# Two expert units fetch their token columns by a transposing transfer of their own, and the first weight's low part moves to VectorE

## The edit

Item 0 is split wholly on VectorE, its first half in four pieces and its second half in one, in the last head, and GpSimd no longer splits any of it. The windows of units 1 and 2 are filled by transposing transfers of their own 512 rows (`bring`), straight into the window, and ScalarE no longer copies them. The three transposing transfers that fill `xT` (`bring_all`) are issued later: the first after the load of item 4, the others after the load of item 5. In the position chain on VectorE the write of the width table comes five operations later, and two reciprocals become one.

```diff
@@ SP queue
-            sp.wait_ge(scattered, 16 * TT)
-            parts = xs.bitcast(BF16)
-            for c in range(ROUNDS):
-                tokens = slice(c * GROUP, (c + 1) * GROUP)
-                sp.dma_start_transpose(xT_parts.rearrange("p a j c -> p (a j) c")[:, :, tokens], parts[tokens, 0:2 * DM])\
-                    .then_inc(columns_in[c], 16)
             sp.wait_ge(table_ready, 1)
...
+            begin = [sp.value_load(table[0:1, T_START + u:T_START + u + 1], min_val=0, max_val=NTOK - WMAX)
+                     for u in range(1, 3)]
+            sp.wait_ge(scattered, 16 * TT)
+            rows_parts = xs.bitcast(BF16)
+
+            def bring(u):
+
+                to = window[u % 2][:, :, :, :].rearrange("p a j c -> p (a j) c")
+                sp.dma_start_transpose(to, rows_parts[bass.ds(begin[u - 1], WMAX), 0:2 * DM]).then_inc(brought[u % 2], 16)
+
+            def bring_all(c):
+                tokens = slice(c * GROUP, (c + 1) * GROUP)
+                sp.dma_start_transpose(xT_parts.rearrange("p a j c -> p (a j) c")[:, :, tokens], rows_parts[tokens, 0:2 * DM])\
+                    .then_inc(columns_in[c], 16)
+
+            bring(1)
+            sp.wait_ge(h_ready, KF)
+            bring(2)
             for k in range(RING, 2 * BLOCKS):
                 slot_free(k)
...
+                if k == RING:
+                    bring_all(0)
+                if k == RING + 1:
+                    bring_all(1)
+                    bring_all(2)
@@ TensorE, hidden(u, f)
-                    if u:
-                        pe.wait_ge(staged[u % 2], (u + 1) // 2)
+                    if u > 2:
+                        pe.wait_ge(staged[u % 2], (u + 1) // 2 - 1)
+                    elif u:
+                        pe.wait_ge(brought[u % 2], 16)
...
+                elif u == 0 and f == KF // 2:
+                    pe.wait_ge(second_half, 1)
@@ ScalarE, stage and its calls
-                    for c in range(2 if u == 1 else ROUNDS):
+                    for c in range(ROUNDS):
                         act.wait_ge(columns_in[c], 16)
...
-            stage(1, slice(0, 2 * KD))
             take_output_block(0)
             take_start(2)
             for f in range(KF):
                 take_hidden(1, f)
-                if f in STAGE_AT:
-                    i = STAGE_AT.index(f)
-                    stage(2, slice(3 * i, min(3 * i + 3, 2 * KD)))
@@ VectorE
+            def second_split():
+
+                halves = [x.rearrange("p (j n) -> p j n", j=KD)[:, :, F // 2:F] for x in (low[0][:, :], ring[0][:, :], upper[0][:, :, 1])]
+                V.tensor_tensor(halves[0], halves[1], halves[2], ALU.subtract).then_inc(second_half, 1)
...
                 if h == NH - 1:
-                    first_split(2)
+                    for j in range(KD):
+                        first_split(j)
+                    second_split()
...
-            first_split(3)
...
-            V.tensor_scalar(table[0:1, T_COUNT:T_COUNT + E], count[0:1, :], float(WMAX), float(WMIN), ALU.min, ALU.max)\
-                .then_inc(width_ready, 1)
             own.link(V.tensor_scalar(extra[:, :], count[:, :], -float(WMAX), 0.0, ALU.add, ALU.max))
...
             own.link(V.tensor_scalar(jump[:, :], jump[:, :], over_sum[:, E:E + 1], float(NTOK), ALU.subtract, ALU.add))
+            V.tensor_scalar(table[0:1, T_COUNT:T_COUNT + E], count[0:1, :], float(WMAX), float(WMIN), ALU.min, ALU.max)\
+                .then_inc(width_ready, 1)
...
-            for b in range(BATCH):
-                V.reciprocal(rows_out[:, b * T:(b + 1) * T, DM], pick[:, b * T:(b + 1) * T]).then_inc(gate_ready, 1)
+            V.reciprocal(rows_out[:, :, DM], pick[:, :]).then_inc(gate_ready, 1)
@@ GpSimd
-                if h == NH - 2:
-                    first_split(0)
                 for t in range(DVE_TILE + 1, T):
                     low_part(h, t)
-                    if h == NH - 2 and t == DVE_TILE + 1:
-                        first_split(1)
...
-            split_half(0, 1)
             for k in range(1, 2 * BLOCKS):
```

More of the change, by code:

```diff
@@ L53 @@
 GWORDS = 2 * KD * GC
-STAGE_AT = [1, 3, 5]
 EARLY_WIDTHS = 5
@@ L391, in build @@
         w_split = sem("w_split")
+        second_half = sem("second_half")
         first_parts = sem("first_parts")
@@ L397, in build @@
         wo_rest = sem("wo_rest")
+        brought = [sem(f"brought_{x}") for x in ("even", "odd")]
         staged = [sem(f"staged_{x}") for x in ("even", "odd")]
@@ L584, in _ @@
                 if n == 1:
-                    sp.wait_ge(staged[(BLOCKS - 1) % 2], BLOCKS // 2)
+                    sp.wait_ge(staged[(BLOCKS - 1) % 2], BLOCKS // 2 - 1)
                     sp.dma_start(wo[:, :, :], w_out.rearrange("(j p) n -> p j n", p=P)).then_inc(wo_loaded, 16)
@@ L807, in hidden @@
                     pe.wait_ge(first_parts, KD)
+                elif u == 0 and f == KF // 2:
+                    pe.wait_ge(second_half, 1)
                 elif f % (KF // 2) == 0:
-                    pe.wait_ge(w_split, 2 * k + f // (KF // 2))
+                    pe.wait_ge(w_split, 2 * k - 1 + f // (KF // 2))
                 if m >= 4:
@@ L829, in outputs @@
                     if c % (KD // 2) == 0:
-                        pe.wait_ge(w_split, 2 * k + c // (KD // 2))
+                        pe.wait_ge(w_split, 2 * k - 1 + c // (KD // 2))
                     if u:
@@ L1048, in stage @@
                 if lo == 0:
-                    for c in range(2 if u == 1 else ROUNDS):
+                    for c in range(ROUNDS):
                         act.wait_ge(columns_in[c], 16)
-                    if u > 1:
-                        act.wait_ge(h_ready, KF * (u - 1))
+                    act.wait_ge(h_ready, KF * (u - 1))
                 rows = xT[:, bass.ds(starts[u], 2 * KD * NTOK - NTOK + WMAX)]
@@ L1287, in first_split @@
             def first_split(j):
-                if j == 2:
+                if j == 0:
                     dve.wait_ge(w_loaded[0], 16)
@@ L1613, in split_half @@
                     .then_inc(w_split, 1)
[L1615 to L1624, removed]
             key_low(0)
@@ L1650, in _ @@
             pool.wait_ge(pos_ready, 1)
-            pool.wait_ge(gate_ready, BATCH)
+            pool.wait_ge(gate_ready, 1)
             pool.wait_ge(row_lo_ready, NH)
```

## What the kernel has to compute

```python
def _attn_ref(q, k, v, proj):            # 2 batches, 8 heads, 768 tokens, 64 wide
    ...
    mask = q_bucket[:, :, :, None] == k_bucket[:, :, None, :]
    ...
    return np.matmul(attn, v).astype(np.float32)

def _moe_ref(x, w_gate, w1, w2):         # x: 1536 x 512, 8 experts, inner width 1024
    logits = x @ w_gate
    expert_idx = np.argmax(logits, axis=1)
    ...
    for e in range(E):
        mask = expert_idx == e
        xe = x[mask]
        h = np.maximum(xe @ w1[e], 0.0)
        ye = h @ w2[e]
        out[mask] = gate_w[mask, None] * ye

def _moe2_ref(x, w_gate, w_val, w_out, rms_g):   # 1536 x 512, inner width 1536
    xn = x / rms * rms_g
    g = xn @ w_gate
    return (silu(g) * (xn @ w_val)) @ w_out      # silu written out in the original
```

## Baseline

| what | value |
|---|---|
| time, median of 3 executions | 632.31 us (629.84 to 632.4) |
| time of the profiled execution | 629.59 us |
| span of the profiled execution | 627.8 us |
| TensorE busy (matmul) | 559.3 us, 89% of the span |
| VectorE busy | 411.2 us, 65% |
| GpSimd busy | 385.6 us, 61% |
| ScalarE busy | 337.4 us, 54% |
| chain that ended last | TensorE 67%, VectorE 16%, GpSimd 6%, issue 4%, DMA 3% |
| DMA in all | 94.34 MB, mean 150 GB/s |

### Its profile

One profiled execution on the slowest core, in us unless ns is written; L12 is line 12 of the kernel. 1 busy time (PEld: TensorE's weight loads), 2 busy tenths in 40 slices (PEclk: granted clock), 3 DMA queues, 4 the chain that ended last, 5 costly groups with the idle time before them and its releaser, 6 DMA issues.

```text
span 627.8 us, 14274 instructions
## 1 busy us (share of the span) xinstructions
PE 559.3 (89%) x5880; PEld 455.7 (73%) x5892; DVE 411.2 (65%) x693; ACT 337.4 (54%) x569; POOL 385.6 (61%) x239
## 2 busy tenths in 40 slices
PE   1789999999999958699999999557999999999995
PEld 0257666666676658699999999545888888888884
DVE  6678888899888578344444446677888555555551
ACT  1156555565555543285666668647665655465542
POOL 5097697787877956989999798502222432234223
PEclk9999999999999987899999999976999999999999
DMA  5976768558647924997777779960000010001001
GB/s 151 252 182 157 166 152 199 121 145 218 127 96 190 403 79 157 189 303 294 268 267 270 252 287 273 358 244 0 1 1 1 25 43 1 0 2 67 1 1 67
DMA packets 59872, 94.34 MB, mean 150 GB/s; under 512 B 30432, under 2 KB 35104, under 8 KB 58784
## 3 DMA queue, kind: packets, MB, share of 16 engines
q1 hardware_dynamic: 57888, 87.12, 47.7%
q0 software_dynamic: 1920, 6.31, 2.6%
HBM read 76.98 MB, written 6.30 MB: 133 GB/s over the span
## 4 chain that ended last, share of the span: by engine, by line
PE 67%; DVE 16%; POOL 6%; issue 4%; DMA 3%; ACT 2%; SPq 1%; POOLq 0%; DVEq 0%; ACTq 0%
PE psum L899 11%; PE psum L891 10%; PE psum L926 5%; PE psum L927 5%; PE psum L626 4%; PE psum L842 3%; PE psum L844 3%; PE psum L843 3%; PE psum L820 3%; PE psum L822 3%; PE psum L821 3%; POOL low L1612 3%; DVE psum L1250 3%; PE psum L640 3%; PE psum L641 2%
## 5 line engine op out<-in xcount | busy, mean ns | idle before, releaser
L1590 POOL TENSOR_TENSOR probs_lo<-probs 128x768 bf16<-128x768 f32 x80 | 119.3, 1499 | 56.3 <-ACT probs L1010 55.9
L1674 POOL TENSOR_TENSOR s_rest<-gv,s_high 128x512 fp32r<-128x512 f32 x36 | 54.2, 1506 | 152.9 <-ACT s_high L1172 152.9
L1612 POOL TENSOR_TENSOR low<-ring 128x2048 bf16<-128x2048 f32 x39 | 139.0, 3601 | 8.6 <-DMA ring<-in_moe_w 8.6
L1010 ACT ACTIVATE probs<-psum 128x384 f32<-128x384 f32 x192 | 92.6, 489 | 73.6 <-PE psum L641 71.1
L1250 DVE TENSOR_REDUCE psum<-psum 128x1 f32<-128x768 f32 x96 | 88.6, 960 | 16.3 <-PE psum L626 15.5
L891 PE MATMUL psum<-cols_high,parts 128*128 128x512 f32 x288 | 77.9, 393 | 6.1 <-DVE parts L1481 3.8
L1038 ACT ACTIVATE hT<-psum 128x512 bf16<-128x512 f32 x80 | 47.4, 598 | 50.0 <-PE psum L822 50.0
L1445 DVE SCALAR_TENSOR_TENSOR hT<-psum,hT 128x512 bf16<-128x512 f32 x80 | 53.7, 689 | 29.7 <-ACT hT L1038 28.7
L842 PE MATMUL psum<-hT,ring 128*128 128x0 bf16 x320 | 67.7, 235 | 4.8 <-POOL low L1612 2.0
L891 PEld LDWEIGHTS psum<-cols_high,parts 128*128 128x128 f32 x288 | 54.5, 190 | 18.2 <-issue 6.9
L843 PE MATMUL psum<-hT,ring 128*128 128x0 bf16 x320 | 67.7, 235 | 0.0
(11 more groups left out here) (217 smaller groups left out, 1429.4 us busy)
## 6 DMA issues: line engine op xcount, KB each, us to landing
ring<-in_moe_w SPq DMA_DIRECT2D x20, 2048.0 KB, 8.6
pair_in<-in_qk SPq DMA_DIRECT2D x8, 1152.0 KB, 5.7
head<-in_qk SPq DMA_DIRECT2D x16, 384.0 KB
head<-in_qk SPq DMA_DIRECT2D x32, 192.0 KB, 6.1
head<-pair_in SPq DMA_DIRECT2D x32, 192.0 KB, 3.1
value<-in_v SPq DMA_DIRECT2D x16, 192.0 KB, 6.5
ring<-in_moe_w_gate SPq DMA_DIRECT2D x4, 768.0 KB, 10.6
ring<-in_moe_w_val SPq DMA_DIRECT2D x4, 768.0 KB, 11.7
```

The source lines that it names most:

```text
L1010: nc.scalar.activation(probs[h % 2][:, t, half * HALF:(half + 1) * HALF], bank(ST_BANK + n % 2)[:, 0:HALF], ACT.Exp, scale=SCALE).then_inc ...
L1590: G.tensor_tensor(probs_lo[par][:, t, :], probs[par][:, t, :], probs_up[par][:, t, :], ALU.subtract)\
L1612: G.tensor_tensor(half_of(lower, k, side), half_of(whole, k, side), half_of(high, k, side), ALU.subtract)\
```

## Forecast, written ahead of the run

TensorE was taken as the engine to keep fed. Outputs 1 would end 6 to 7 us earlier, a wait before hidden 3 would take 2 to 5, some 3 to 4 would remain: 628.5 us, 623 to 634 in 8 of 10 cases.

## On the chip

Slower: a run takes 0.98% more time than it did.

The changed kernel is slower by about 1.0%: 637.3 us, median of 5 executions (635.67 to 639.91), against 632.12 us before (629.84 to 632.4). The ratio is 1.0098, with a 95% interval of 1.0077 to 1.0119. The profiled execution of the changed kernel is the longest of its five (639.91 us, span 638.1 us), so the two traces differ by more than the medians, 10.3 against 5.2 us. What follows compares stretches of the traces rather than their ends.

A forecast was written before the change was run, and what follows sets the result against it.

The forecast's parts named there:

- 6 to 7 us off up to the end of outputs 1: Hidden 2 and outputs 1 would end 6 to 7 us earlier, about 291 us instead of 297.5.
- a wait for unit 3's columns: Before hidden 3, TensorE would wait some 2 to 5 us for the copy of unit 3's window.
- transfer work would be added: After the scatter, five transposing transfers instead of three would need about 23 us of the SP queue from 255 us.
- the slow case: Loads and transpositions slow each other, unit 3's columns come after 300 us, the clock drops; about 636 us, slower 0.14.
- VectorE had idle time in the last head: In the last head of attention, the split of item 0 would fit into VectorE's idle time.
- 5 us as removed in hidden 0: In hidden 0, TensorE's 4.0 us wait for GpSimd's split of item 0, with the lower clock behind it, would go.
- The 1 us for two small pieces off GpSimd and a shorter position chain: Near the end of attention GpSimd loses two small pieces and the position chain one reciprocal, together 1 us.
- The copies of two windows that leave ScalarE: The copies of units 1 and 2 leave ScalarE, which would save TensorE perhaps 1 us.
- The way to the other side that was named: After the scatter, loads and transpositions slow each other and the wait takes back all; about 636 us, slower 0.14.

## Review

### Why the prediction was wrong

The main cause of the slowdown is transfer work. From the end of the scatter to the arrival of the columns of unit 3 (the fourth expert), five transposing transfers and two weight loads keep the DMA engines full (a mean share of 1.12 from 261 to 305 us). TensorE stands 7.6 us in front of unit 3's `hidden` part (hidden 3) and then works off its first results at half the clock: from the first product to the third result took 5.4 us, before the change 3.0. With one of the five transpositions moved behind that stretch, which also let the second load go earlier, the wait was 0.6 us and the time 628.59 us, 8.7 us less than the changed kernel's 637.3 (about 8 us by the ratios, as the two were timed in different comparisons).

The prediction was faster, 628.5 us, in a range of 623 to 634; measured were 637.3 us. It took 6 to 7 us off up to the end of outputs 1 (hidden 2 in fact ended 1.8 us earlier) and gave back 2 to 5 us for a wait for unit 3's columns. Point by point:

- That transfer work would be added, and that unit 3's window would be the new wait, was right. The size was not: this is the term that failed. The last columns were put at 288 to 293 us and the wait at 2 to 5 us; they came at 299.67 us and the wait was 7.6 us. The estimate priced a transposition by those of the kernel before (4.7 us of the SP queue), which ran with no load between them, and began at 255 us; five at that price are 23 us of the queue. That price holds without loads: with the three fills issued ahead of both loads the five took 23.0 us (258.07 to 281.03). In the changed kernel the five and the two loads took 41.4 us, 258.29 to 299.67, where 33 to 38 had been allowed, and the queue was held for 37.6 us; a fill behind a load held it for 11.94 us. The rest is the scatter, 3.2 us later. The arrival of the first of the two loads in the kernel before (280.94 us) had been read as about 10 us behind the last transposition; by the rows it is 11.8. The clock behind the wait, 0.50, was put only into the slow case.
- That VectorE had idle time in the last head into which the split of item 0 would fit was wrong; the prediction gave it no price. The idle stretch before was 6.0 us long, and the split took 10.4: beside GpSimd's subtractions the four pieces took 1.70 us each and the second half 3.55 us. At the 0.74 and 0.90 us of VectorE's two pieces before it would have been 5.9 to 7.2 us, by an estimate that takes the second half as four such pieces. So VectorE came late to the last head's own work, and the logits were ready 2.9 us later after allowing for a start 0.3 us later. With the split and the position chain alone (the scatter's VectorE work) the last head was as late, and the time was 0.3% above that of before. The Trainium skill, page "SBUF — State Buffer", section "Who interferes with whom", states that a VectorE instruction with two SBUF inputs contends with a GpSimd instruction that reads SBUF. The trace agrees: both were slower while they overlapped (GpSimd 2.26 instead of 1.47 us). But the two pieces before ran beside a working GpSimd too, one at a time; why they took only 0.74 and 0.90 us no run shows.
- The prediction counted 5 us as removed in hidden 0, whose second half had waited 4.0 us for GpSimd's part of the split. That was true of this wait and not of the end. It did vanish, but before the change unit 1's window was complete at 271.75 us, just when TensorE came to it. With the split alone, hidden 0 ended 2 us earlier and hidden 1 began 2.7 us later. Only together with unit 1's own transfer did the gain reach hidden 1, and then it was 4.7 us from the end of the scatter (+3.2) to hidden 1's first result (-1.5).
- The 1 us for two small pieces off GpSimd and a shorter position chain was mis-sized. The chain from the last head's logits to the positions took 7.33 us before and 7.31 us after. The 0.92 us that the width table's write had cost was no property of that write: it ran while GpSimd subtracted rows (231.55 to 232.47 us). With the write moved back, the next operation (`extra`) took 0.86 us in the same place beside the same subtraction.
- The copies of two windows that leave ScalarE were to save TensorE perhaps 1 us. From the first result of hidden 1 to the last of hidden 2 it was 15.92 us instead of 16.27, so 0.35.
- The way to the other side that was named, loads and transpositions slowing each other until the gain is gone, at about 636 us, is what happened, with the columns at 299.67 us instead of after 300; slower had been given a chance of 0.14.

The two causes don't add up. With the new transfers alone the kernel was 1.1% slower, with the split and the chain alone 0.3%, with both 1.0%. Unit 3's columns came at 299.6 us with the transfers alone and with both, but by different delays: alone, the second transposition waited for hidden 0, which still waited for GpSimd (264.29 us); with both, the scatter was 3.2 us later (262.63 us). When they would have come with neither delay was not run.

The start of hidden 3 carries each result, as the traces show, to within about 1.5 us of the median times (us, differences to the kernel before).

| kernel | first result of hidden 3 | ratio of times |
|---|---|---|
| before | 298.59 | 1 |
| changed | 305.43 (+6.8) | 1.0098 |
| transfers alone | 304.85 (+6.3) | 1.0111 |
| split and chain alone | 301.58 (+3.0) | 1.0030 |
| changed, first fill of xT behind the load of item 9 | 296.12 (-2.5) | 0.9973 |
| changed, fills ahead of the loads | 304.44 (+5.9) | 1.0118 |

Some of this is the single execution: the last two kernels have the same front part as the changed one, yet their hidden 2 ended at 286.13 and 286.33 us, the changed kernel's at 287.51. After TensorE's pause ahead of the gather of unit 0's columns its clock came back later in the changed kernel's trace (0.63 against 0.94 and 0.84 from 244 to 248 us).

### What to carry to other kernels

When a change shortens a chain by adding transfers, add up the DMA engines' work between the point where the data becomes available and the point where each consumer needs it, loads included; if the engines are full throughout, look for a transfer that nobody needs yet and move it behind the stretch. Here that gave the time back, while the same work in another order within the stretch only chose who waited. A wait that ends last on one engine may be covered by another that ends at the same time, so look for the second one, here a window that was complete just when TensorE came to it, before you count the first as gain. And idle time of VectorE beside a busy GpSimd isn't free: price a piece there from rows in which both run one instruction after the other, and compare the sum with the length of the gap.

### What the runs showed of the hardware that had not been expected

- A transposition moves 1 MB (512 rows of 1024 bfloat16 columns). When three followed each other with no load among them the DMA engines were full and moved 224 GB/s (257 to 270 us before, share 1.19; 190 to 266 in stretches of 3 us); loads moved 401 GB/s at a share of 1.02 (281 to 284 us). The Trainium skill, page "Advanced Engine Details and Errata", section "X-Bar Transpose (TRN2)", says that transposing transfers are as fast as regular ones and expects 350 to 400 GB/s. The traces here show clearly less, a little over half of what the loads moved, and the measurement decides.
- The SP queue is held longer by a transposition when loads are ahead of it: 4.2 to 5.4 us with little ahead, 11.94 us behind a load, 19.46 us for two behind two loads (with the first fill moved away). What in the queue makes it wait no run shows. Loads behind it on the queue stand as long: hidden 1's last result was taken at 278.87 us, which frees item 6's slot, and its load was issued at 295.92 us.
- After 7.6 us without work TensorE came back at a granted clock of 0.50, the lower of its two levels (1.2 and 2.4 GHz); results of hidden 3 came 1.78 and 1.59 us apart instead of 0.92. With the first fill of xT moved behind the load of item 9 it had no such pause, and the clock stayed at 1.00.
